# Attention of the last two chunks placed earlier, and the operands of the second layer made in another order

### What does this kernel compute?

```python
def _attn_ref(q, k, v, i_gate, f_gate, o_gate):          # (2, 8, 768, 40)
    ...
    for t in range(S):
        m_new = np.maximum(f_gate[:, :, t] + m, i_gate[:, :, t])
        f_stab = np.exp(f_gate[:, :, t] + m - m_new)
        i_stab = np.exp(i_gate[:, :, t] - m_new)
        m = m_new
        C = f_stab[:, :, None, None] * C + i_stab[:, :, None, None] * np.einsum('bhd,bhe->bhde', vt, kt)
        n = f_stab[:, :, None] * n + i_stab[:, :, None] * kt
        h_tilde = np.einsum('bhde,bhe->bhd', C, qt)
        nq = np.einsum('bhd,bhd->bh', n, qt)[:, :, None]
        denom = np.maximum(np.abs(nq), 1.0)
        o = 1.0 / (1.0 + np.exp(-o_gate[:, :, t]))
        y[:, :, t] = o * h_tilde / denom
    return y
def _moe_ref(x, w_a, w_b, w_out):                        # 1536 tokens, 320 -> 1536 -> 320
    return ((x @ w_a) * (x @ w_b) @ w_out)
def _moe2_ref(x, w_in, w_out):                           # 320 -> 2048 -> 320
    h = x @ w_in
    return (np.maximum(0.01 * h, h) @ w_out)
def reference(**kwargs):
    ...
    x = attn_out.transpose(0, 2, 1, 3).reshape(B * S, H * D)
    x = _moe_ref(x=x, **moe_kwargs)
    return _moe2_ref(x=x, **moe2_kwargs)
```

### Which lines change?

Chunk 4 of the attention begins at place 47 instead of 50, chunk 5 at 56 instead of 60. The first pair of weights and the first group of tokens are made by POOL alone. The splits that ACT and DVE do for pair 1, group 1, pairs 2 and 3 stand in other tiles, the one of group 1 on DVE in two halves in two tiles, and pairs 4 to 7 use ACT and DVE too, in rounds 1 to 4 of the second layer. The load of pair 1 goes ahead of that of group 1. In the second layer the copies of the outputs and of x1 stand elsewhere, and so do parts of project_out in the first and the last round.

```diff
--- before.py
+++ after.py
@@ -74,13 +74,17 @@
 PAIR0_AT = NT1 * W1C + AB
 
-SHARED_AT = {36: ("w", 0), 37: ("x", 0), 39: ("x", 1), 41: ("w", 1), 43: ("w", 2), 45: ("w", 3)}
+
+ALONE = [("w", 0), ("x", 0)]
+SHARED_AT = {41: ("w", 1), 43: ("x", 1), 45: ("w", 2), 46: ("w", 3)}
+SECOND_HALF_AT = {44: ("x", 1)}
+SHARED_AT_PAIR = {1: ("w", 4), 2: ("w", 5), 3: ("w", 6), 4: ("w", 7)}
 SHARED = 4
-MADE = [*SHARED_AT.values(), *(("w", p) for p in range(SHARED, NPAIR)), ("x", N2 - 1)]
-
-START = {1: 13, 2: 24, 3: 35, 4: 50, 5: 60}
+MADE = [*ALONE, *SHARED_AT.values(), *SHARED_AT_PAIR.values(), ("x", N2 - 1)]
+
+START = {1: 13, 2: 24, 3: 35, 4: 47, 5: 56}
 STEP_AT = (0, 1, 2, 3, 4, 5, 6, 8)
 
 GATES_PARTS_AT = (0, 2, 4)
@@ -550,8 +554,9 @@
                     load_a(c + 1)
             load_w2(0)
             load_ops(0)
+            load_w2(1)
             load_ops(1)
-            for p in range(1, NPAIR):
+            for p in range(2, NPAIR):
                 load_w2(p)
             load_ops(2)
             for g in range(N2):
@@ -686,20 +691,23 @@
                     state_decayed(c)
                     k_decayed(c)
 
-            sums(("w", 0))
-            sums(("x", 0))
-            finish(("w", 0))
+            prepare(("w", 0))
+            prepare_out(0)
+            prepare(("x", 0))
+            sums(("w", 1))
             sums(("x", 1))
-            finish(("x", 0))
-            sums(("w", 1))
-            finish(("x", 1))
             sums(("w", 2))
             finish(("w", 1))
             sums(("w", 3))
+            finish(("x", 1))
             finish(("w", 2))
+            sums(("w", 4))
             finish(("w", 3))
+            sums(("w", 5))
             for p in range(SHARED, NPAIR):
-                prepare(("w", p))
+                if p + 2 < NPAIR:
+                    sums(("w", p + 2))
+                finish(("w", p))
                 prepare_out(p)
             prepare(("x", 2))
 
@@ -808,7 +816,7 @@
                 act.wait_ge(summed, 4 * MADE.index(what) + 4)
                 act.activation(mixed, rest, ACT.Identity).then_inc(rest_rounded, 1)
                 kind, p = what
-                if kind == "w":
+                if kind == "w" and p < SHARED:
                     act.activation(w2_out(p, 0, 0, False, 2), w2_out(p, 1, 0, True, 2),
                                    ACT.Identity).then_inc(out_rounded, 1)
 
@@ -889,18 +897,27 @@
                     copy_x1(Tile(t.n - LAG))
                 attention(2 * t.n + 1)
             for n in range(N2 * NPAIR):
-                if n:
+                if n == 1:
+
+                    copy_m1(n)
                     hidden_high2(2 * n - 1)
-                copy_m1(n)
-                if n:
+                    copy_m5(n)
                     gate2(2 * n - 1)
-                copy_m5(n)
-                if n == 1:
-                    copy_x1(Tile(TILES1 - 1))
-                elif n > 1 and n % NPAIR == 1:
-                    copy_outputs(n // NPAIR - 1)
+                else:
+                    if n:
+                        hidden_high2(2 * n - 1)
+                    copy_m1(n)
+                    if n:
+                        gate2(2 * n - 1)
+                    copy_m5(n)
                 hidden_high2(2 * n)
                 gate2(2 * n)
+                if n == 0:
+                    copy_x1(Tile(TILES1 - 1))
+                elif n % NPAIR == 0:
+                    copy_outputs(n // NPAIR - 1)
+                if n in SHARED_AT_PAIR:
+                    round_rest(SHARED_AT_PAIR[n])
             hidden_high2(2 * N2 * NPAIR - 1)
             gate2(2 * N2 * NPAIR - 1)
             copy_outputs(N2 - 1)
@@ -1057,6 +1074,19 @@
                 nc.vector.tensor_tensor(hl[:, t.n % 3, 0:t.size], banks[:, t.bank, 0:t.size],
                                         hh[:, t.n % 3, 0:t.size].bitcast(F32), ALU.subtract).then_inc(low_done, 1)
 
+            def first_half(what):
+                _, _, mixed, rest, _ = parts(what)
+                rows, cols = low_rows(what), slice(0, BW // 2)
+                dve.wait_ge(rest_rounded, MADE.index(what) + 1)
+                nc.vector.tensor_tensor(mixed[rows, cols], rest[rows, cols], mixed[rows, cols].bitcast(F32),
+                                        ALU.subtract)
+
+            def second_half(what):
+                _, _, mixed, rest, _ = parts(what)
+                rows, cols = low_rows(what), slice(BW // 2, BW)
+                nc.vector.tensor_tensor(mixed[rows, cols], rest[rows, cols], mixed[rows, cols].bitcast(F32),
+                                        ALU.subtract).then_inc(rest_split, 1)
+
             def low_rest(what):
                 _, _, mixed, rest, _ = parts(what)
                 rows = low_rows(what)
@@ -1146,25 +1176,31 @@
             for t in [Tile(n) for n in range(TILES1)]:
                 gate(t)
                 hidden_low(t)
-                if t.n in SHARED_AT:
+                if t.n in SECOND_HALF_AT:
+                    second_half(SECOND_HALF_AT[t.n])
+                elif SHARED_AT.get(t.n) in SECOND_HALF_AT.values():
+                    first_half(SHARED_AT[t.n])
+                elif t.n in SHARED_AT:
                     low_rest(SHARED_AT[t.n])
                 attention(2 * t.n)
                 if t.n >= LAG and Tile(t.n - LAG).last:
                     add_x1(Tile(t.n - LAG))
                 attention(2 * t.n + 1)
             for n in range(N2 * NPAIR):
+                if n > 1 and n % NPAIR == 1:
+                    copy_outputs(n // NPAIR - 1)
                 first_sum(n)
+                if n == 1:
+                    add_x1(Tile(TILES1 - 1))
                 if n:
                     hidden_low2(2 * n - 1)
-                if n > 1 and n % NPAIR == 1:
-                    copy_outputs(n // NPAIR - 1)
                 sum_c12(n)
                 second_sum(n)
-                if n == 1:
-                    add_x1(Tile(TILES1 - 1))
                 hidden_low2(2 * n)
                 sum_c21(n)
                 sum_c22(n)
+                if n in SHARED_AT_PAIR:
+                    low_rest(SHARED_AT_PAIR[n])
             hidden_low2(2 * N2 * NPAIR - 1)
             copy_outputs(N2 - 1)
 
@@ -1428,23 +1464,31 @@
 
             for n in range(N2 * NPAIR):
                 before = [Tile(TILES1 + 2 * n + x) for x in (-2, -1)]
-
                 for m in (1, 6, 5, 2):
                     product(m, n)
-                if n:
+                if n == 0:
+
+                    product(3, n)
+                    product(7, n)
+                    project_out(before[0])
+                    product(4, n)
+                    project_out(before[1])
+                elif n < N2 * NPAIR - 1:
                     project_out(before[0], range(0, 1))
-                else:
-                    project_out(before[0])
-                product(3, n)
-                product(7, n)
-                if n:
+                    product(3, n)
+                    product(7, n)
                     project_out(before[0], range(1, NI))
                     project_out(before[1], range(0, 2))
+                    product(4, n)
+                    project_out(before[1], range(2, NI))
                 else:
+                    project_out(before[0], range(0, 1))
+                    product(3, n)
+                    product(7, n)
+                    project_out(before[0], range(1, NI - 1))
+                    product(4, n)
+                    project_out(before[0], range(NI - 1, NI))
                     project_out(before[1])
-                product(4, n)
-                if n:
-                    project_out(before[1], range(2, NI))
             for n in range(TILES - 2, TILES):
                 project_out(Tile(n))
```

### Where does the old version spend its time?

How to read it: one execution, slowest core, us unless ns; L and a number is a source line. 1 busy time by engine, 2 the same in 40 slices (tenths; PEclk the granted TensorE clock), 3 DMA queues, 4 the chain that set the end, 5 groups by cost and what they waited for, 6 DMA issues and landing times.

```text
span 441.4 us, 8341 instructions
## 1 busy us (share of the span) xinstructions
PE 424.9 (96%) x3231; PEld 387.9 (88%) x3231; DVE 224.5 (51%) x425; ACT 194.0 (44%) x407; POOL 177.1 (40%) x141
## 2 busy tenths in 40 slices
PE   8899999999999999998759999999999999999997
PEld 6799999999878888886548888999999999999996
DVE  5644848565355354455164443554445544454543
ACT  5669473633633522235113333543444434444442
POOL 0898932230230120064596589999019400000000
PEclk9999999999999999999969999999999999999999
DMA  6999235352061010131302243100031000010001
GB/s 186 388 328 385 78 87 217 87 237 70 11 242 39 30 33 2 51 124 59 113 0 79 77 142 120 50 1 2 1 95 61 0 2 1 1 60 1 1 1 61
DMA packets 14249, 38.90 MB, mean 88 GB/s; under 512 B 1770, under 2 KB 3754, under 8 KB 12930
## 3 DMA queue, kind: packets, MB, share of 16 engines
q1 hardware_dynamic: 13598, 37.21, 24.5%
q10 hardware_dynamic: 612, 1.16, 1.0%
HBM read 33.13 MB, written 2.05 MB: 80 GB/s over the span
## 4 chain that ended last, share of the span: by engine, by line
PE 84%; issue 3%; POOL 3%; SPq 3%; DVE 3%; DMA 2%; ACT 2%; ACTq 0%; DVEq 0%; POOLq 0%
PE banks L1316 26%; PE banks L1396 19%; PE banks L1349 18%; PE banks L1376 13%; PE banks L1186 3%; POOL x_raw L628 3%; PE banks L1223 2%; SPq L474 2%; DMA qk_buf<-qk 1%; PE banks L1212 1%; PE banks L1232 1%; DMA x_raw<-x 1%; PE banks L1198 1%; ACT x_parts L809 1%; PE banks L1242 1%
## 5 line engine op out<-in xcount | busy, mean ns | idle before, releaser
L1316 PE MATMUL banks<-x_parts,w_slots 128*128 128x256 f32 (+1 forms) x768 | 145.4, 343 | 7.5 <-DVE hidden_low L1057 3.7
L1316 PEld LDWEIGHTS banks<-x_parts,w_slots 128*128 128x128 f32 x768 | 121.0, 192 | 24.9 <-DVE hidden_low L1057 4.5
L1349 PE MATMUL banks<-x_parts,w_parts 128*128 128x256 f32 x672 | 92.4, 283 | 0.2 <-ACT m_copy L819 0.2
L1349 PEld LDWEIGHTS banks<-x_parts,w_parts 128*128 128x128 f32 x672 | 87.6, 191 | 0.7 <-ACT m_copy L819 0.4
L1396 PE MATMUL banks<-w_parts,hidden_high 128*128 128x320 f32 x348 | 79.0, 310 | 1.2 <-ACT y_out L856 0.9
L834 ACT ACTIVATE hidden_high<-banks 128x512 fp32r<-128x512 f32 x48 | 28.7, 598 | 90.2 <-DVE banks L1102 52.4
L1376 PE MATMUL banks<-hidden_high,w_slots 128*128 128x256 f32 (+1 forms) x240 | 64.9, 344 | 1.3 <-DVE x L1113 1.3
L1051 DVE TENSOR_TENSOR banks<-banks,a_copy 128x256 f32<-128x256 f32 (+1 forms) x48 | 27.1, 564 | 74.8 <-PE banks L1316 67.6
L1396 PEld LDWEIGHTS banks<-w_parts,hidden_high 128*128 128x128 f32 x348 | 56.9, 189 | 1.8 <-DVE hidden_low L1108 1.3
L1396 PE MATMUL banks<-w_parts,hidden_low 128*128 128x320 f32 x180 | 55.6, 309 | 0.0
L804 ACT ACTIVATE hidden_high<-banks 128x256 fp32r<-128x256 f32 (+1 forms) x48 | 23.5, 490 | 72.4 <-DVE banks L1051 69.2
(11 more groups left out here) (133 smaller groups left out, 494.4 us busy)
## 6 DMA issues: line engine op xcount, KB each, us to landing
w_raw<-w SPq DMA_DIRECT2D x12, 576.0 KB, 6.8
qk_buf<-qk SPq DMA_DIRECT2D x5, 1024.0 KB, 9.2
weights<-a_scratch SPq DMA_DIRECT2D x5, 1024.0 KB, 7.5
w_raw<-w SPq DMA_DIRECT2D x8, 512.0 KB, 3.8
w_raw<-w SPq DMA_DIRECT2D x7, 320.0 KB, 4.2
tok_buf<-tok SPq DMA_DIRECT2D x5, 336.0 KB, 3.3
tok_buf<-tok SPq DMA_DIRECT2D x5, 320.0 KB, 5.2
o_gate<-og SPq DMA_DIRECT2D x5, 320.0 KB, 2.9
```

The source lines that it names most:

```text
L1316: ins = nc.tensor.matmul(banks[:, bank, 0:t.size], w, xs[:, xi, t.cols], start=(n == 0), stop=(n == len(terms) - 1))
L1349: ins = nc.tensor.matmul(banks[:, bank, 0:CT], operand(pair_r[p], P, pa, a), operand(ops_r[g % 2], CT, pb, b), start=(first and k == 0), s ...
```

### How long did it take before?

| what | value |
|---|---|
| time, median of 3 runs (lowest to highest) | 444.09 us (443.49 to 444.42) |
| the profiled execution: time, span | 443.21 us, 441.4 us |
| PE busy | 424.9 us (96%) |
| PE weight loads busy | 387.9 us (88%) |
| DVE, ACT, POOL busy | 224.5, 194.0, 177.1 us |
| the second layer's first product begins | 266.7 us |

### What did the forecast say?

The prediction took PE to bound the kernel nearly everywhere. Savings of 10.8 + 1.3 + 0.9 = 13.0 us gave 431.1 us; a 0.3 us allowance made it 431.4 us, range 429.6 to 435.0 us in 8 of 10 cases.

### Faster or slower?

New time over old: 0.9632, so faster.

| | before | after |
|---|---|---|
| median time (runs) | 444.25 us (4) | 427.76 us (4) |
| lowest to highest | 443.49 to 444.46 us | 427.62 to 428.02 us |
| ratio, 95% interval | | 0.9632, 0.9616 to 0.9649 |
| profiled execution: time, span | 443.21 us, 441.4 us | 427.77 us, 426.0 us |
| PE busy | 424.9 us (96%) | 420.0 us (99%) |

Two rows of the page after show it at once: PE's row of tenths has no dip between the first slice and the last, and the row of the granted clock (PEclk) has no slice under 9.

The account below looks back on a forecast made before the run.

Parts of the forecast that it names:

- PE idles 7.3 us before the two products of tile 41, and half clock adds 3.5 us: 10.8 us.: First layer, tile 41: PE idles while ACT and DVE wait for POOL's late sums, then runs slowly; moving the split saves 10.8 us.
- The wait for the sum x1, 1.3 us: PE's wait for x1, behind a 3.22 us split on DVE; that split leaves DVE, saving 1.3 us.
- The earlier output copies can take away the 0.9 us at the group borders.: Second layer, borders of token groups: copying outputs earlier can remove PE's waits there, saving 0.9 us.
- 0.3 us lost for the splits of pairs 4 to 7 on ACT and DVE.: Second layer: these splits now run on ACT and DVE, for which the forecast allowed a loss of 0.3 us in all.
- 444.1 us as the base of a sum taken from a span of 441.4 us.: Whole kernel: the starting time of 444.1 us from which the forecast took its savings of 13.0 us.
- The rival: Tiles 41 to 46 or rounds 1 to 4: POOL's late sums stall PE, giving 447 us; held unlikely, chance of slower 0.04.

### Why the forecast had the direction and most of the gain, and fell 3.6 us short

The main cause is the stall before tile 41, and the split placed later removes it. In the kernel before, ACT and DVE came right behind tile 39 to split the second token group, whose load is issued only at 206.4 us and whose sums end on POOL at 219.2 us. Until then neither served the tiles, and 10.8 us were lost (two tiles, from the start of tile 40 at 212.39 us to that of tile 42, took 21.70 us instead of twice 5.44 us). The lines of the kernel before:

```profile
206.37 0.67 SPq L470 DMA_DIRECT2D x_raw<-x  x1
...
213.87 5.34 POOL L628 TENSOR_TENSOR x_raw<-x_raw 128x512 f32<-128x512 f32 x4 [10.18 <-DMA x_raw<-x]
...
219.24 1.70 ACT L809 ACTIVATE x_parts<-x_raw 128x1792 fp32r<-128x1792 f32 x1 [7.06 <-POOL x_raw L628]
```
```profile
234.09 3.79 PE L1316 MATMUL banks<-x_parts,w_slots 128*128 128x512 f32 x16
```

Moving that split to tile 41 alone, with pairs 1 to 3 following, took the kernel from 444.0 to 432.1 us, while moving the attention alone left the stall and gave 2.7 us. The new order inside the second layer alone gave 3.0 us (444.0 to 441.1 us). These three parts together took 428.2 us, against 427.8 us for the whole change.

- **PE idles 7.3 us before the two products of tile 41, and half clock adds 3.5 us: 10.8 us.** The sum was right, the price put on the clock was not. Undisturbed, tile 41 would start at 217.83 us and its product b 1.82 us later. Product b began at 228.95 us, 9.3 us late, and DVE's chain set all of it; the slow clock of product a was hidden inside. Behind it the clock cost 1.5 us (5.14 us to the next tile instead of 3.62 us). In the kernel with only the second layer reordered, product a ran at full clock, PE idled 5.3 instead of 3.7 us before product b, and product b began at the same time (228.99 us). So, as an estimate from these starts, without the slow clock 9.3 of the 10.8 us would have stayed, and not 7.3 us. In the kernel before, the granted clock was 1.00 while PE stood idle before product a (217.90 to 221.56 us) and 0.53 from there to 225.20 us, while product a ran. The Trainium skill, "TensorE: Matmul & The Clock Gate", Part 1, states that the clock is either 1.2 or 2.4 GHz and that the idle state is the slow one; the trace agrees, 8 matmuls of 512 columns taking 3.65 us behind an idle time and 2.06 us in the execution that granted 1.00; there the same 3.58 us of idle time came first, and the clock fell only in the next idle time.
- **The wait for the sum x1, 1.3 us, goes because the first token group's split, which stood ahead of it, leaves DVE.** It went, and from tile to tile it was worth 1.6 us. It also stays away when the whole change is kept but the attention put back (428.2 us), as forecast. The reason was too narrow: with the earlier attention alone, and the split still on DVE, it went too (444.0 to 441.3 us).
- **"The earlier output copies can take away the 0.9 us at the group borders."** This is the step that failed. The second layer gave 2.6 us in the trace, and 3.0 us when its new order was run alone. The borders between the token groups were worth 0.64 + 0.73 = 1.4 us, not 0.9 us. Rounds 0 to 2 gave 0.8 us and the end 0.4 us, and the forecast had counted neither, though the list of PE's waits in the kernel before has them (0.2, 0.3 and 0.2 us). All five waits cost some 0.2 us more than their idle time. With 2.6 us in place of 0.9 us the forecast would have been 429.7 us, just inside its range of 429.6 to 435.0 us.
- **0.3 us lost for the splits of pairs 4 to 7 on ACT and DVE.** Not seen in the second layer, whose rounds stay at 6.88 us. A loss of 0.3 us stands at the last tile of the first layer instead, behind DVE's split of pair 2, which took 3.90 us beside a subtraction of POOL. That the allowance has the same size is luck.
- **444.1 us as the base of a sum taken from a span of 441.4 us.** The profiled execution was a mild one (443.21 us; the four timed ones have a median of 444.25 us). One thing that varies with the execution can be read. From the start of product b to tile 42 the slow clock cost 1.5 us in this execution; in the traces of the kernels with only the second layer reordered and with only the attention moved it cost 2.2 and 3.0 us, though the same split causes the stall. No other execution of the kernel before has a trace, and the mean granted clock does not order the times: two executions of the kernel with the second layer reordered, both at 0.992, took 440.0 and 441.4 us. So the cause of this 1.0 us stays open. Another 0.6 us is chance: the first layer's first product starts at 17.95 us before and 17.34 us after, and anywhere from 17.11 to 18.61 us in the eight traces.
- **The rival: POOL, with two operands to make alone, falls behind, and ACT and DVE wait for it elsewhere.** It did not come. The second group's sums end at 226.7 us, 4.8 us before ACT wants them.

By size: 1.0 us base, 0.6 us start, 1.7 us in the second layer (2.6 against 0.9 us) and 0.3 us for x1. Together 3.6 us, against the 3.8 us (16.5 less 12.7) by which the forecast gain fell short. The second layer is the largest of these terms.

### What carries over to other kernels?

Work that an in-order engine does on the side must stand behind the moment at which its input is surely there; a load that waits for a late result sets that moment, and moving the consumer by two tiles gave nearly three quarters of this gain. Read the loss of a stall from the starts of equal steps (tile to tile, round to round), not from idle time plus slow time: here the idle time left out 0.2 to 0.3 us of each wait, and a slow stretch lay inside a wait. Count every small wait of a bound engine, and take the base and the sum from the same execution.

### What did the runs show of the hardware?

**A short wait of PE costs more than its idle time.** Idle times of 0.42 and 0.50 us made rounds 0.64 and 0.73 us longer, 1.28 us made a tile 1.56 us longer. The Trainium skill, "Perfetto Trace Analysis", section "Tensor Engine Instruction (MATMUL, LD_WEIGHTS)", states that a matmul's end in the profile is estimated and not observed. The trace fits this: a matmul is shown for 0.39 us and the next begins 0.23 us after it, so a wait appears to begin later than the row of starts breaks. At the wait of 1.28 us this makes 0.16 us of the difference, and the first matmul behind it, shown for 0.50 us, the rest.

**A DVE split with both inputs in SBUF stands still while POOL subtracts.** The same split of 32x1792 took 2.02 us with POOL idle and 2.25, 3.22 and 5.84 us where it began while a subtraction of POOL (4 or 2 us long) was running. In these three it ended 1.9 us after POOL's instruction, however long that one still ran. In the kernel before:

```profile
220.94 3.99 POOL L636 TENSOR_TENSOR x_parts<-x_raw,x_parts 128x1792 fp32r<-128x1792 f32 x1
...
224.89 4.92 POOL L628 TENSOR_TENSOR w_raw<-w_raw 128x256 f32<-128x256 f32 x4
```

POOL ends this subtraction at 224.93 us; DVE's split of the second token group, begun at 220.97 us, takes 5.84 us and ends at 226.81 us. The four adds of POOL that overlap it take 4.92 us, and 3.18 us where DVE leaves them alone. The Trainium skill, "GPSIMD Engine Reference", section "1. Specifications", states that the two share their interfaces to SBUF and contend when a DVE instruction has two SBUF inputs; the rows agree and put the price of this one at 3.8 us (5.84 less 2.02). It lies inside the stall of 10.8 us; no run removed it alone.
